# A two-layer kernel behind a gated scan: a shorter distance between the layers, another order of the first steps, other banks in the tail

## The edit

- Distance: up2 and down2 are of groups n-9 and n-11, in place of n-10 and n-12. Rounds 9, 10 and 11 have an order of their own on TensorE and ScalarE: up1 of group 10 stands ahead of down1 of group 7, up1 of group 11 ahead of up2 of group 1.
- At the first round of each tile, down2 stands between down1 of the last step and up2 of the first; x2_round follows absolute, and x2_rest stands inside numerator. That last down1 takes all products with g_hi first.
- Start: x goes ahead of the weights on both hardware queues; the first weight piece is rounded and its rest taken in halves; 15 unneeded matmuls on zeros run from the start, and 3 between the first products. Pieces 1 to 3 are rounded on VectorE, none but piece 0 on ScalarE; piece 4 comes by transfers, and the first two casting transfers are issued ahead of GpSimd's loop.
- x1_round and x1_rest of tile 1 stand ahead of other work of round 6.
- Tail: the products of up2 alternate between layer one's banks and layer two's.

```diff
...
 Q_ONE = 1.0 + 1e-6
-LAG_DOWN1, LAG_UP2, LAG_DOWN2 = 2, 10, 12
+LAG_DOWN1, LAG_UP2, LAG_DOWN2 = 2, 9, 11
 LAG_RELU = LAG_UP2 + 1
 EARLY_GATES = 3
-AHEAD = 9
+AHEAD, BETWEEN = 15, 3
 def build(nc, x, f_logit, coefs, w_in1, w_out1, w_in2, w_out2, out):
...
         gate_tanh, gate_exp, gate_plus1, gate_recip, gate_ready = (sem(k) for k in ("gate_tanh", "gate_exp", "gate_plus1", "gate_recip", "gate_ready"))
-        gated, scanned, carried = sem("gated"), sem("scanned"), sem("carried")
+        gated, scanned, carried, filled = (sem(k) for k in ("gated", "scanned", "carried", "filled"))
         x1hi_ready, x1lo_ready = sem("x1hi_ready"), sem("x1lo_ready")
...
             return h2 if n < STEPS + 2 and n % 2 else h1
+        def h2_of(m):
+            return h1 if m > LAST_TILE and m % 2 else h2
         def scan_step(t):
...
                         key=lambda p: (use_lag[p[0]] + p[1] * STEPS // WQ, p))
-        HI_ACT, HI_DVE, LO_DVE, LO_POOL = (0, 1, 3), (2, 4), (0, 1), (2, 3, 4)
-        SPLIT = len(HI_ACT) + len(HI_DVE)
-        CAST_STEP, NEGATE_STEP, ADD_STEP = -SPLIT, 1 - SPLIT, 2 - SPLIT
+        HI_DVE, LO_DVE, LO_POOL = (1, 2, 3), (1,), (2, 3)
+        SPLIT = 1 + len(HI_DVE)
+        CAST_STEP, NEGATE_STEP, ADD_STEP = -SPLIT - 2, 1 - SPLIT, 2 - SPLIT
+        def first_half(z, i):
+            return z[:, :, i * GC * P:(i + 1) * GC * P]
         def hi_wait(eng, c):
-            if c in HI_ACT:
-                eng.wait_ge(w_hi_act, HI_ACT.index(c) + 1)
-            else:
-                eng.wait_ge(w_hi_dve, HI_DVE.index(c) + 1)
+            eng.wait_ge(w_hi_dve, HI_DVE.index(c) + 1)
         def split_wait(eng, c):
-            if c in LO_DVE:
-                eng.wait_ge(w_lo_dve, LO_DVE.index(c) + 1)
+            if c == 0:
+                eng.wait_ge(w_lo_dve, 2)
+            elif c in LO_DVE:
+                eng.wait_ge(w_lo_dve, LO_DVE.index(c) + 3)
             elif c in LO_POOL:
...
             x0_in(sp, 0)
-            x0_in(sp, 1)
-            load_piece(sp, 1)
             for t in (1, 2):
...
                     gate_in(sp, t, k)
-            for c in range(2, SPLIT):
+                load_piece(sp, t)
+            for c in range(3, SPLIT):
                 load_piece(sp, c)
...
                     split_wait(pe, pieces.index((w, n * WQ // STEPS)))
+            def ahead(count):
+                for _ in range(count):
+                    nc.tensor.matmul(y2[:, 0, :], g1[0][:, 0, 0, 0:P], g1[0][:, 0, 0, :], start=True, stop=True)
             def up1_first():
-                hi_wait(pe, 0)
+                def half(wi, xi, k):
+                    for c in range(GC):
+                        last = nc.tensor.matmul(h1[:, c, 0:HEAD], win[0][wi][:, k, c * P:(c + 1) * P], x1[xi][:, k, 0:HEAD],
+                                                start=wi == xi == k == 0, stop=wi == 1 and k == KD - 1)
+                    return last
+                pe.wait_ge(w_hi_act, 1)
+                pe.wait_ge(x1hi_first[0], 1)
+                half(0, 0, 0)
+                ahead(BETWEEN)
+                pe.wait_ge(x1hi_first[1], 1)
+                half(0, 0, 1)
                 for k in range(KD):
                     pe.wait_ge(x1lo_first[k], 1)
+                    half(0, 1, k)
+                pe.wait_ge(w_lo_dve, 1)
+                half(1, 0, 0)
+                half(1, 0, 1).then_inc(up1_done, 1)
+            def down1_last(n):
+                t, s = divmod(n, STEPS)
+                tok = width(t)
+                for part, weights in enumerate(((0, 1), (0,))):
+                    if part == 0:
+                        pe.wait_ge(g1hi_done, n + 1)
+                    else:
+                        g1lo_wait(pe, n)
                     for c in range(GC):
-                        for part in x1:
-                            nc.tensor.matmul(h1[:, c, 0:HEAD], win[0][0][:, k, c * P:(c + 1) * P], part[:, k, 0:HEAD],
-                                             start=k == 0 and part is x1[0], stop=False)
-                weight_wait(0, 0)
-                for c in range(GC):
-                    for k in range(KD):
-                        last = nc.tensor.matmul(h1[:, c, 0:HEAD], win[0][1][:, k, c * P:(c + 1) * P], x1[0][:, k, 0:HEAD],
-                                                start=False, stop=k == KD - 1)
-                last.then_inc(up1_done, 1)
+                        for d in range(KD):
+                            for i in weights:
+                                last = nc.tensor.matmul(y1[:, d, 0:tok], wout[0][i][:, GC * s + c, d * P:(d + 1) * P], g1[part][:, n % 2, c, 0:tok],
+                                                        start=False, stop=part == 1 and c == GC - 1)
+                last.then_inc(down1_done, 1)
             def up1(n):
...
                     need(pe, x2lo_ready, t)
+                if s == STEPS - 1 and t:
+                    down1_last(n)
+                    return
                 g1lo_wait(pe, n)
...
                     pe.wait_ge(num_done, STEPS + 2)
-                need(pe, relu_done, m)
-                up(h2, win[1][:2], x2, s, width(t)).then_inc(up2_done, 1)
+                if m == LAST_TILE + 1:
+                    pe.wait_ge(num_done, GROUPS)
+                else:
+                    need(pe, relu_done, m if m <= LAST_TILE else m - 1)
+                up(h2_of(m), win[1][:2], x2, s, width(t)).then_inc(up2_done, 1)
             def down2(m):
...
                     last.then_inc(y_half[d], 1)
-            hi_wait(pe, 0)
-            for _ in range(AHEAD):
-                nc.tensor.matmul(y2[:, 0, :], win[0][0][:, 0, 0:P], win[0][0][:, 0, 0:TOK], start=True, stop=True)
+            pe.wait_ge(filled, 1)
+            ahead(AHEAD)
             for n in range(GROUPS + LAG_DOWN2):
-                order = ((up1, 0), (down2, LAG_DOWN2), (down1, LAG_DOWN1), (up2, LAG_UP2))
+                order = ((up1, n), (down2, n - LAG_DOWN2), (down1, n - LAG_DOWN1), (up2, n - LAG_UP2))
                 if n <= STEPS:
-                    order = ((up1, 0), (down1, LAG_DOWN1 + 1))
+                    order = ((up1, n), (down1, n - LAG_DOWN1 - 1))
                 if n == STEPS + 1:
-                    order = ((up1, 0), (down1, LAG_DOWN1 + 1), (down1, LAG_DOWN1))
-                if n > GROUPS:
-                    order = ((down1, LAG_DOWN1), (up2, LAG_UP2), (down2, LAG_DOWN2))
-                for stage, lag in order:
-                    if layer1(n - lag):
-                        stage(n - lag)
+                    order = ((up1, n), (down1, STEPS - 2), (up1, n + 1), (down1, STEPS - 1))
+                if n == STEPS + 2:
+                    order = ((up2, 0), (down1, STEPS), (up1, n + 1), (up2, 1))
+                if n == STEPS + 3:
+                    order = ((down1, STEPS + 1), (down2, 0), (up2, 2))
+                if n % STEPS == 1 and n > STEPS + 1:
+                    order = ((up1, n), (down1, n - LAG_DOWN1), (down2, n - LAG_DOWN2), (up2, n - LAG_UP2))
+                if n > GROUPS + 1:
+                    order = ((up2, n - LAG_UP2), (down2, n - LAG_DOWN2))
+                for stage, group in order:
+                    if layer1(group):
+                        stage(group)
         @block.scalar
...
             gate_in(act, 0, 1)
+            x0_in(act, 1)
             load_piece(act, 0)
...
                 act.activation(y_sb[:, :, 0:width(t)], y2[:, :, 0:width(t)], ACT.Copy).then_inc(y_ready, 1)
-            def round_piece(c):
-                hi, _, raw = piece_of(c)[1]
-                act.wait_ge(w_loaded[c], 16)
+            def round_half(i):
+                hi, _, raw = (first_half(z, i) for z in piece_of(0)[1])
+                act.wait_ge(w_loaded[0], 16)
                 act.activation(hi, raw, ACT.Copy).then_inc(w_hi_act, 1)
...
                 g2_wait(act, m - 1)
-                act.activation(relu, h2[:, :, 0:tok], ACT.Relu).then_inc(relu_done, 1)
+                act.activation(relu, h2_of(m)[:, :, 0:tok], ACT.Relu).then_inc(relu_done, 1)
                 if m == LAST_TILE + 1:
                     y_copy(TILES - 2)
+                if m == LAST_TILE - 1:
+                    x2_round(TILES - 1)
                 act.wait_ge(relu_done, m + 1)
...
                 affine_gate(0, k)
-            round_piece(0)
+            for i in range(2):
+                round_half(i)
             for k in range(KD):
...
                 act.activation(x1[0][:, k, 0:HEAD], hid_sb[:, k, 0:HEAD], ACT.Copy).then_inc(x1hi_first[k], 1)
-                if k == 0:
-                    round_piece(1)
-            for t in (1, 2):
-                for k in range(KD):
-                    tanh_gate(t, k)
+            for k in range(KD):
+                tanh_gate(1, k)
             for n in range(GROUPS + LAG_DOWN2 + STEPS):
...
                     reciprocal(n - 1)
-                if n == GROUPS + 2:
-                    x2_round(t - 1)
-                if s == 2 and 0 <= t - 1 < TILES - 1:
-                    x2_round(t - 1)
```

(76 more changed lines are left out.)

## What the kernel has to compute

```python
def _attn_ref(x, f_logit, lower_bound):        # x, f_logit: (1, 6080, 256)
    sig = 1.0 / (1.0 + np.exp(-f_logit))
    f = lower_bound + (1.0 - lower_bound) * sig
    for t in range(S):
        h = f[:, t] * h + (1.0 - f[:, t]) * x[:, t]
        y[:, t] = h
    return y
def _moe_ref(x, w_in, w_out, a, b):            # (6080, 256) -> 2048 -> 256
    h = x @ w_in
    P = a[0] + a[1] * h + a[2] * h**2 + a[3] * h**3
    Q = 1.0 + np.abs(b[0]) * np.abs(h) + np.abs(b[1]) * h**2
    return (P / (Q + 1e-06)) @ w_out
def _moe2_ref(x, w_in, w_out):                 # (6080, 256) -> 2048 -> 256
    return np.maximum(x @ w_in, 0.0) ** 2 @ w_out
def reference(...):
    return _moe2_ref(_moe_ref(_attn_ref(...)), ...)
```

## The kernel as it stood

| | before |
|---|---|
| time, median of 3 runs | 1089.86 us (1089.46 to 1090.16) |
| profiled execution: time, span | 1094.19 us, 1092.4 us |
| TensorE matmuls busy | 1057.3 us, 97% of the span, x4617 |
| VectorE busy | 953.3 us, 87%, x807 |
| ScalarE busy | 880.3 us, 81%, x887 |
| GpSimd busy | 250.6 us, 23%, x122 |
| mean granted TensorE clock | 0.984 of full speed |

### Its profile

One profiled execution on the slowest core, in us unless ns is written; L12 is line 12 of the kernel. 1 busy time (PEld: TensorE's weight loads), 2 busy tenths in 40 slices (PEclk: granted clock), 3 DMA queues, 4 the chain that ended last, 5 costly groups with the idle time before them and its releaser, 6 DMA issues.

```text
span 1092.4 us, 12182 instructions
## 1 busy us (share of the span) xinstructions
PE 1057.3 (97%) x4617; PEld 878.1 (80%) x4617; DVE 953.3 (87%) x807; ACT 880.3 (81%) x887; POOL 250.6 (23%) x122
## 2 busy tenths in 40 slices
PE   5687999999999999999999999999999999999998
PEld 4666888888888888888888888888888888888887
DVE  6998899998998999999999899899899999887722
ACT  6877788887888888878887888788888887887654
POOL 3463221222221221212121212121212121212000
PEclk9788999999999999999999999999999999999999
DMA  6675210010000000001000001000000000000000
GB/s 208 128 153 104 39 40 1 17 26 14 20 20 20 20 19 20 20 10 29 20 10 29 1 20 39 1 20 20 20 20 20 20 20 1 1 20 1 0 20 20
DMA packets 21146, 33.61 MB, mean 31 GB/s; under 512 B 1376, under 2 KB 9312, under 8 KB 21088
## 3 DMA queue, kind: packets, MB, share of 16 engines
q1 hardware_dynamic: 11616, 20.55, 5.9%
q0 software_dynamic: 9056, 11.54, 5.4%
q10 hardware_dynamic: 416, 0.75, 0.2%
HBM read 26.61 MB, written 6.23 MB: 30 GB/s over the span
## 4 chain that ended last, share of the span: by engine, by line
PE 90%; DVE 4%; issue 2%; ACT 2%; DMA 1%; POOL 0%; DVEq 0%; ACTq 0%; POOLq 0%
PE y L260 45%; PE h L260 44%; DVE g_hi L579 1%; DVE lin_sb L569 1%; DVE relu_sb L584 1%; ACT q_sb L445 0%; DVE relu_sb L586 0%; DVE p_sb L572 0%; DMA win_hi<-moe_w_in_dram 0%; PE y L346 0%; DMA gate_first<-f_logit_dram 0%; DVE p_sb L590 0%; PE h L291 0%; DVE q_sb L588 0%; DVE g_lo L592 0%
## 5 line engine op out<-in xcount | busy, mean ns | idle before, releaser
L694 POOL TENSOR_TENSOR g_lo<-relu_sb,g_hi 128x1024 fp32r<-128x1024 f32 (+1 forms) x85 | 203.3, 2391 | 714.7 <-ACT q_sb L445 689.0
L260 PE MATMUL y<-g_hi,wout_hi 128*128 128x512 f32 (+1 forms) x768 | 301.5, 393 | 16.4 <-POOL g_lo L687 14.0
L260 PE MATMUL h<-x_hi,win_hi 128*128 128x512 f32 (+1 forms) x764 | 298.6, 391 | 7.7 <-DVE p_sb L572 5.0
L260 PE MATMUL y<-g_lo,wout_hi 128*128 128x512 f32 (+1 forms) x768 | 300.6, 391 | 0.0
L260 PE MATMUL y<-g_hi,wout_lo 128*128 128x512 f32 (+1 forms) x768 | 300.4, 391 | 0.0
L260 PE MATMUL h<-x_lo,win_hi 128*128 128x512 f32 (+1 forms) x764 | 297.9, 390 | 0.0
L260 PE MATMUL h<-x_hi,win_lo 128*128 128x512 f32 (+1 forms) x764 | 297.7, 390 | 0.0
L424 ACT ACTIVATE relu_sb<-h 128x1024 f32<-128x1024 f32 (+1 forms) x96 | 97.8, 1018 | 146.3 <-PE h L260 129.1
L260 PEld LDWEIGHTS y<-g_hi,wout_hi 128*128 128x128 f32 x768 | 146.6, 191 | 48.3 <-issue 15.7
L569 DVE TENSOR_TENSOR lin_sb<-lin_sb,h 128x1024 f32<-128x1024 f32 (+1 forms) x96 | 115.4, 1202 | 75.3 <-ACT q_sb L445 75.1
L260 PEld LDWEIGHTS h<-x_hi,win_hi 128*128 128x128 f32 x764 | 144.8, 189 | 38.4 <-issue 4.8
(11 more groups left out here) (68 smaller groups left out, 955.0 us busy)
## 6 DMA issues: line engine op xcount, KB each, us to landing
hid_sb<-x_dram SPq DMA_DIRECT2D x11, 512.0 KB, 3.7
gate_sb<-f_logit_dram SPq DMA_DIRECT2D x20, 256.0 KB, 2.6
out_dram<-y_sb SPq DMA_DIRECT2D x10, 512.0 KB, 2.8
wout_hi<-moe_w_out_dram POOLq DMA_DIRECT2D x6, 512.0 KB, 4.4
wout_lo<-moe_w_out_dram POOLq DMA_DIRECT2D x6, 512.0 KB, 6.9
win_hi<-moe_w_in_dram POOLq DMA_DIRECT2D x5, 512.0 KB, 4.2
win_lo<-moe_w_in_dram POOLq DMA_DIRECT2D x5, 512.0 KB, 7.5
win_raw<-moe_w_in_dram SPq DMA_DIRECT2D x2, 512.0 KB, 8.1
```

The source lines that it names most:

```text
L260: last = nc.tensor.matmul(dst, w[wi], m[mi], start=start and i == 0, stop=stop and i == 2)
L694: nc.gpsimd.tensor_tensor(lo, act2, hi.bitcast(F32), ALU.subtract).then_inc(g2lo_done, 1)
```

## A guess before measuring

TensorE was taken to bound the steady part and tail, layer one's chain through ScalarE and VectorE the first 110 us; 2.5 + 2.3 + 1.4 + 3 + 2.5 + 1.5 = 13.2 us, from 1089.9 to about 1077 us, range 1072 to 1083.

## Timing with the edit

About level: a run takes 0.36% less time than it did.

| | before | after |
|---|---|---|
| time, median of 11 executions | 1089.77 us | 1086.76 us (1084.93 to 1087.82) |
| ratio of after to before, 95% interval | | 0.9964 [0.9954, 0.9975] |
| profiled execution: time, span | 1094.19, 1092.4 us | 1087.39, 1085.6 us |
| mean granted TensorE clock in it | 0.984 | 0.992 |

The change makes the kernel faster by 3.0 us in the medians; 13.2 us were forecast. The profiled pair lies 6.8 us apart, because the first profiled execution of before took 4.4 us more than the usual one. Three executions took 1777.0, 1777.4 and 2735.1 us (one each of the kernel before, GpSimd's rest later, x2_round first); no ratio counts them, and the medians of these two experiments are given without them.

The account below looks back on a forecast made before the run.

Parts of the forecast that it names:

- this term, 2.5 us: Layer two one group nearer: TensorE does one more up2 in time otherwise idle, about 2.5 us.
- 1.5 us of half clock: TensorE in the first 110 us: about 1.5 us of half clock after the long waits goes.
- VectorE's idle time ahead of numerator of group 8: up1 of tile 1 came late; x1_rest moved forward should give back 1.4 us.
- The first scan and the start: x ahead of weights, halved piece, TensorE already at full clock: numerator of group 0 some 2.5 us sooner.
- The casting transfer: ScalarE's 1.84 us wait and VectorE's in round 2, with rounding taken off ScalarE: 2.3 us.
- Round 9: up1 of group 10 ahead of the 3.76 us wait for g_lo: VectorE's 3.14 us idle goes, 3 us.
- TensorE bounds the steady part and the tail: TensorE is busy 939.55 of 940 us at full clock, the tail as dense; neither can get shorter.
- 1.5 us at each of 11 boundaries: Counter-case at tile boundaries: ScalarE or VectorE late by 1.5 us at all 11 loses 16.5 us, about 1093 us.

Follow-up runs that it names:

- GpSimd's rest later: The change with GpSimd's rest of g2 of group 0 made to wait for g_lo of group 9: 1085.02 us, ratio to before 0.9951.
- x2_round first: The change with x2_round of tile 0 ahead of linear of group 10 on ScalarE: 1086.30 us, ratio to before 0.9961.

## Review

### Why the prediction was wrong

In this section a group is one step of one tile, and a round one pass of the loop. Numerator is what VectorE does first with the product of up1; its start in group n tells how far the chain from layer one's up1 to its down1 has come. x_hi and g_hi are the rounded parts that up and down read, x_lo and g_lo the rests. "The second trace" is that of the kernel before in an execution of 1090.0 us, next to the first trace of 1094.19 us.

**The main cause of the measured 3 us.** Layer two stands one group nearer, and so TensorE does one more up2 while it would have been idle: 2.4 us of matmuls. In two comparable traces TensorE's last wait, for g_lo of group 9, ends at 102.82 us before and at 102.71 us after, and the work behind it, 985.4 and 982.9 us, is 2.5 us less. With the new steps alone, on the old start, it ends at 102.94 us with the same 2.5 us less, and the kernel took 1088.12 us against 1089.92. The prediction had this term, 2.5 us, and it is right. Its other terms had the chain through ScalarE and VectorE reach that wait some 9 us sooner, and had 1.5 us of half clock go behind it, and there it failed: the chain reaches the wait at the same time, and the half clock was not in the usual execution. The paragraphs below take the terms one by one.

**Removed from the wrong execution: about 4 us.** The prediction took its terms from a trace of 1094.19 us and subtracted them from a median of 1089.86 us. The kernel before, unchanged and profiled anew at 1090.0 us, no longer has much of what was to be removed. VectorE's idle time ahead of numerator of group 8 (1.4 us forecast) is not there, nor the half clock behind the last wait (within the 1.5 us forecast: 986.9 us of remaining work in the one trace, 985.4 in the other), and ahead of numerator of group 10 VectorE is idle for 1.94 us where the first trace has 3.14; 1.2 us of that forecast of 3 us belonged to the slow execution too. What should have warned is the profiled execution's own time, 4.3 us above the median, and the granted clock: 0.80 from 69 to 110 us in the trace used, 0.96 in the other. A matmul of 448 columns occupies 0.57 us at the low of the two clocks (1.2 and 2.4 GHz) and 0.36 at the high one, and which ones are slow differs between the two traces. The Trainium skill, page "TensorE: Matmul & The Clock Gate", Part 1, says that the number of matmuls at the low clock at a kernel's start differs from one run of a kernel to the next. These two traces agree, and show it far behind the start too.

**The first scan and the start: 2.5 us forecast, nothing measured.** The forecast was that with x ahead of the weights, the first piece in halves and a TensorE already at full clock, numerator of group 0 would start 2.5 us sooner. x did arrive about 1.1 us sooner. But the piece of weights, now behind it, landed at 8.5 us, where it had been there by 6.6; TensorE stood idle for 2.31 us between its 15 unneeded matmuls and the first product; then it ran at half clock, with 3 more unneeded matmuls in between. Numerator of group 0 started at 17.36 us, where it had been 17.22 to 17.38. With 24 unneeded matmuls and none in between it started at 14.90 us, and the kernel took 1084.67 us. So about the forecast size was available, though 0.6 us of it came from a weight piece that landed that much sooner in that trace, and the failed step was "a TensorE already at full clock in its first products".

**The casting transfer: 2.3 us forecast, 1.9 us measured, then lost.** The term was for casting transfers issued early and for rounding taken off ScalarE. Against before, numerator was 0.14 us late at group 0 and 1.75 us ahead at group 2. With the new start alone under the old order of rounds the lead of 2.0 us lasted to the end of the trace (span 1086.1 against 1088.2 us), though the medians of 1089.27 and 1089.92 us do not separate the two. In the whole change 0.9 us of the lead went before group 8, where x1_round (ScalarE's rounding of tile 1) waited 1.98 us for TensorE, which had just run nine matmuls at half clock:

```profile
55.26 0.60 PE L267 MATMUL y<-g_hi,wout_hi 128*128 128x448 f32 x1 [3.20 <-POOL g_lo L763]
```

```profile
62.07 1.06 ACT L438 ACTIVATE x_hi<-hid_sb 128x1024 fp32r<-128x1024 f32 x1 [1.98 <-PE h L267]
```

With 24 unneeded matmuls, with GpSimd's rest later and with x2_round first, edits that lie elsewhere, that wait was 0.38 to 0.49 us and group 8 followed group 2 after 44.4 us, as in the second trace of before (44.33), and not after 45.2; so this loss seems to belong to the profiled execution, though no second trace of the change shows it. The rest went in round 10, next.

**Round 9: 3 us forecast; the wait was moved, not removed.** The forecast was that with up1 of group 10 ahead of down1 of group 7 VectorE's idle time of 3.14 us ahead of numerator of group 10 would go. It did go, and from group 9 to group 10 it is 10.53 us in place of 11.58; but from group 10 to group 11 it is 10.88 in place of 8.99. TensorE's wait for g_lo of group 7 did fall, from 4.37 to 1.61 us, since up1 of group 10 now fills it. But then TensorE waits for x_lo ahead of up2 of group 0, 3.15 us, and runs its next eight matmuls at half clock. (The row at 89.79 us names no releaser; VectorE's x_lo ends at 89.69 us, and the experiment with x2_round first moved both.) From the wait ahead of down1 of group 6 to that ahead of down1 of group 9 its waits are 0.68 + 4.37 + 0.47 + 2.04 = 7.56 us before and 1.21 + 1.61 + 3.15 + 0.88 = 6.85 us after. The prediction had no term for that wait. What follows is its second cost. Timeline of ScalarE in the change:

```profile
93.95 0.92 ACT L470 ACTIVATE relu_sb<-h 128x896 f32<-128x896 f32 x1 [1.86 <-PE h L267]
94.90 0.95 ACT L480 ACTIVATE g_hi<-relu_sb 128x896 fp32r<-128x896 f32 x1
95.76 0.94 ACT L482 ACTIVATE relu_sb<-relu_sb 128x896 f32<-128x896 f32 x1
96.60 1.04 ACT L463 ACTIVATE win_lo<-win_hi 128x1024 fp32r<-128x1024 f32 x1
97.55 1.05 ACT L498 ACTIVATE q_sb<-q_sb 128x1024 f32<-128x1024 f32 x1
```

ScalarE takes its operations in order. Layer two's squares stand ahead of layer one's reciprocal, and they wait 1.86 us for the late up2. VectorE had delivered the input of the line at 97.55 us by 94.6 us. So numerator of group 10, 1.94 us ahead of before (92.19 against 94.13), is followed by numerator of group 11 at 103.07 against 103.12 us: the lead is gone. Moving one operation of ScalarE, x2_round ahead of linear, cut the wait to 2.18 us and brought group 11 to 9.79 us behind group 10 in place of 10.88; the rest of the lead remains unaccounted for by an experiment. VectorE's 3.05 us operation in the same round was not the cause: with it back at 1.22 us the distance stayed at 10.82 us.

**A collision that the prediction had at nothing.** That operation had another effect. The new steps put GpSimd's rest of layer two's group 0 beside VectorE's quotient of group 9, and one operation of VectorE took 3.05 us there; in both traces of before and with the new start alone it took 1.22 to 1.23 us, and with the new steps alone 3.04. It lies ahead of g_lo of group 9, for which TensorE's last wait stands. With GpSimd's operation held back until that g_lo was there, TensorE's last wait of 0.88 us was gone and the kernel took 1085.02 us, 1.7 us below the change, of which 0.7 us in the trace were there ahead of the edit.

**What was right.** TensorE bounds the steady part and the tail, and neither changed: in the last 45.6 us its matmuls are busy for 42.41 us, where it was 42.37. At the tiles' boundaries x2_round and x2_rest fit behind down2, with 939.60 of 940 us busy; so 1.5 us at each of 11 boundaries, feared for the case that ScalarE or VectorE came late there, did not come. The direction was right, the size was not: 3.0 us, against 13.2.

### What to carry to other kernels

Compare the profiled execution's own time with the median before taking a term from it; where it is longer, look for stretches at half clock and for the idle time that hangs on them, and leave both out of the sum. When a wait is filled by moving work ahead of it, follow the chain to the next stage that needs the same late result, and look at what stands behind that stage in the queue of every engine that runs in order. The gain is the position of the last wait plus the work left behind it; those two numbers check any sum of terms.

### What the runs showed of the hardware

- An unchanged program took 1089.0 to 1094.7 us in all but one of the executions compared here, with a mean granted TensorE clock of 0.994 to 0.984. In the slower of its two traces other engines wait for slow matmuls too: VectorE stands 1.41 us ahead of numerator of group 8 where it does not stand in the other, and 3.14 us ahead of that of group 10 where it stands 1.94.
- A VectorE operation with both tensors in SBUF and a GpSimd operation on SBUF ran as if one waited for the other to end. VectorE's 1.22 us operation, started 0.16 us after GpSimd's of 2.13 us, took 3.05 us and ended 1.08 us after it. It goes the other way as well: with 24 unneeded matmuls GpSimd's operation started 0.54 us after one of VectorE's and took 2.68 us, and VectorE's next one stood for it in turn. Timeline of VectorE, then of GpSimd:

```profile
93.79 1.22 DVE L649 SCALAR_TENSOR_TENSOR q_sb<-q_sb,g_hi 128x1024 f32<-128x1024 f32 x1
95.05 3.04 DVE L653 SCALAR_TENSOR_TENSOR p_sb<-p_sb,coef,q_sb 128x1024 f32<-128x1024 f32 x1
```

```profile
94.33 2.68 POOL L770 TENSOR_TENSOR g_lo<-relu_sb,g_hi 128x896 fp32r<-128x896 f32 x1 [11.80 <-ACT relu_sb L482]
```

  That agrees with the Trainium skill, page "SBUF — State Buffer", section "Who interferes with whom": a VectorE instruction with two inputs in SBUF reads the second through a port that GpSimd uses too, and that port is locked by one of them at a time. It did not set the distance from one numerator to the next, but TensorE's last wait of 0.88 us went away with it.
